# k turned by VectorE in 32 by 32 blocks instead of by TensorE, in a fused attention and MLP kernel

### Which function is being tuned?

```python
def _attn_ref(q, k, v, f_logit):
    f = 1.0 / (1.0 + np.exp(-f_logit))
    for t in range(S):
        state = f[:, :, t, :, None] * state + np.einsum('bhd,bhe->bhde', k[:, :, t], v[:, :, t])
        y[:, :, t] = np.einsum('bhd,bhde->bhe', q[:, :, t], state)
...
xn = x / np.sqrt(np.mean(x * x, axis=-1, keepdims=True) + 1e-06) * rms_g      # 3072 x 384
g = xn @ w_gate                                                               # 384 x 1536
x = (g * sigmoid(g) * (xn @ w_val)) @ w_out                                   # back to 384
return np.maximum(x @ w_in, 0.0) ** 2 @ w_out2                                # 384 x 2048, and back
```

### What does the change do?

From unit 8 on (`by_blocks`) the transposes on TensorE and the copy on ScalarE are left out. VectorE turns the key tile of the next unit with sixteen operations, each of 32 partitions by four pairs by 32 elements, eight in gap 5 behind the scaling of x and eight in gap 6. `new_state` waits for the second eight, and the wait ahead of the second MLP's first down product is for other semaphores.

```diff
+        def by_blocks(u):
+            return u >= 2 * B
...
                 pe.wait_ge(v_loaded[u % IN], 16 * (u // IN + 1))
-                pe.wait_ge(kgn_copied, u + 1)
+                if by_blocks(u):
+                    pe.wait_ge(k_blocks, 2 * (u - 2 * B) + 2)
+                else:
+                    pe.wait_ge(kgn_copied, u + 1)
...
                         turn_x(u)
-                        if u + 1 < UNITS:
+                        if not by_blocks(u + 1):
                             turn_k(u + 1)
...
-                            pe.wait_ge(kgn_copied, UNITS)
+                            pe.wait_ge(kgn_copied, 2 * B)
+                            pe.wait_ge(kv_added, UNITS - B)
...
                     if at == 6:
-                        if u + 1 < UNITS:
+                        if not by_blocks(u + 1):
                             copy_kgn(u + 1)
                         split_x(u)
...
+            def turn_blocks(u, rows):
+                dve.wait_ge(k_gated, u + 1)
+                dve.wait_ge(kv_made, u)
+                for i in rows:
+                    for j in range(P // 32):
+                        block = nc.vector.transpose(
+                            kgn[bass.ts(j, 32), :].rearrange("p (a n) -> p a n", a=PAIRS)[:, :, bass.ts(i, 32)],
+                            cols(u, KEY)[bass.ts(i, 32), :].rearrange("p (a n) -> p a n", a=PAIRS)[:, :, bass.ts(j, 32)])
+                block.then_inc(k_blocks, 1)
...
                     if at == 5:
                         scale_x(u)
+                    if at >= 5 and by_blocks(u + 1) and u + 1 < UNITS:
+                        turn_blocks(u + 1, range(2 * (at - 5), 2 * (at - 5) + 2))
```

More of the change, by code:

```diff
@@ L153, in fused @@
         scores_made, scores_masked = sem("scores_made"), sem("scores_masked")
-        k_turned, kgn_copied = sem("k_turned"), sem("kgn_copied")
+        k_turned, kgn_copied, k_blocks = sem("k_turned"), sem("kgn_copied"), sem("k_blocks")
         y_made, kv_made, kv_added = sem("y_made"), sem("kv_made"), sem("kv_added")
```

### Where does the old version spend its time?

One profiled execution on the slowest core, in us unless ns is written; L12 is line 12 of the kernel. 1 busy time (PEld: TensorE's weight loads), 2 busy tenths in 40 slices (PEclk: granted clock), 3 DMA queues, 4 the chain that ended last, 5 costly groups with the idle time before them and its releaser, 6 DMA issues.

```text
span 956.2 us, 16457 instructions
## 1 busy us (share of the span) xinstructions
PE 937.4 (98%) x7015; PEld 779.5 (82%) x7015; DVE 422.9 (44%) x670; ACT 360.3 (38%) x632; POOL 170.8 (18%) x189
## 2 busy tenths in 40 slices
PE   8998999999999999999999999999999999999996
PEld 7788888888888888888888888888888888888885
DVE  6687735544453554444322254334333343343332
ACT  4555434333333433343233353233333333333332
POOL 1247403121211113031104441001010010010000
PEclk9899999999999999999999999999999999999999
DMA  9741213212111223020023330010110200200101
GB/s 338 280 138 59 75 40 122 83 58 90 59 58 58 91 59 111 4 90 1 1 83 99 99 116 1 34 34 1 33 33 1 67 1 1 66 1 1 34 1 36
DMA packets 34719, 61.08 MB, mean 64 GB/s; under 512 B 2768, under 2 KB 20816, under 8 KB 34640
## 3 DMA queue, kind: packets, MB, share of 16 engines
q1 hardware_dynamic: 34208, 59.88, 19.1%
q10 hardware_dynamic: 432, 0.10, 0.1%
HBM read 50.53 MB, written 9.44 MB: 63 GB/s over the span
## 4 chain that ended last, share of the span: by engine, by line
PE 95%; DVE 2%; issue 1%; POOL 1%; ACT 0%; POOLq 0%; DVEq 0%
PE bank L456 30%; PE bank L495 20%; PE bank L572 20%; PE bank L477 15%; PE bank L370 2%; PE bank L399 1%; PE bank L355 1%; PE bank L384 1%; PE bank L404 1%; PE bank L421 1%; PE bank L430 1%; DVE att L775 1%; PE bank L449 1%; POOL fqk L922 0%; PE bank L473 0%
## 5 line engine op out<-in xcount | busy, mean ns | idle before, releaser
L456 PE MATMUL bank<-xp,wts 128*128 128x512 f32 (+1 forms) x1350 | 308.3, 380 | 0.0
L456 PEld LDWEIGHTS bank<-xp,wts 128*128 128x128 f32 x1350 | 240.6, 188 | 46.0
L572 PE MATMUL bank<-xp,wts 128*128 128x512 f32 x864 | 211.4, 389 | 0.0
L495 PE MATMUL bank<-hp,wts 128*128 128x512 f32 x864 | 211.1, 389 | 0.0
L636 ACT CAST hp<-hp_raw 128x512 fp32r<-128x512 f32 (+1 forms) x171 | 104.2, 609 | 240.7 <-DVE hp_raw L892 152.5
L495 PEld LDWEIGHTS bank<-hp,wts 128*128 128x128 f32 x864 | 162.2, 188 | 33.7
L572 PEld LDWEIGHTS bank<-xp,wts 128*128 128x128 f32 x864 | 162.2, 188 | 33.7
L831 DVE TENSOR_TENSOR hp<-hp_raw,hp 128x512 fp32r<-128x512 f32 (+1 forms) x171 | 125.1, 731 | 93.2 <-ACT hp L636 93.1
L477 PE MATMUL bank<-hp,wts 128*128 128x512 f32 (+1 forms) x675 | 160.3, 382 | 0.0
L913 DVE TENSOR_TENSOR hp_raw<-act_out 128x512 f32<-128x512 f32 x96 | 81.6, 850 | 177.6 <-ACT act_out L715 177.6
L477 PEld LDWEIGHTS bank<-hp,wts 128*128 128x128 f32 x675 | 120.9, 190 | 23.0
(11 more groups left out here) (71 smaller groups left out, 602.0 us busy)
## 6 DMA issues: line engine op xcount, KB each, us to landing
fqk<-in_qkf SPq DMA_DIRECT2D x24, 512.0 KB, 5.0
vn<-in_vt SPq DMA_DIRECT2D x24, 288.0 KB, 5.2
wts_raw<-in_w SPq DMA_DIRECT2D x12, 576.0 KB, 10.0
fqk<-in_qkf SPq DMA_DIRECT2D x24, 260.0 KB, 4.6
fqk<-in_qkf SPq DMA_DIRECT2D x24, 256.0 KB, 3.3
wts_raw<-in_w SPq DMA_DIRECT2D x16, 384.0 KB, 3.4
x2d<-x2s SPq DMA_DIRECT2D x6, 768.0 KB, 5.0
xp_raw<-x2d SPq DMA_DIRECT2D x6, 768.0 KB, 4.2
```

The costliest lines, as they stand in the source:

```text
L456: mm = nc.tensor.matmul(banks[bank][:, 0:tokens.size], wts[:, slot, wpart, bass.ts(t, P)], xp[c % 2][:, xpart, t, tokens], start=(i == 0), ...
L495: mm = nc.tensor.matmul(banks[ACC2[t]][:], wts[:, 2 * j + 1, wpart, bass.ts(t, P)], hp[(N1 + m) % HS][:, hpart, :], start=(j == 0 and i == 0),
L572: mm = nc.tensor.matmul(banks[UP2[m % 4]][:], wts[:, 2 * j, wpart, bass.ts(t, P)], xp[g % 2][:, xpart, t, :], start=(i == 0), stop=(i == 3 ...
```

### What were the times without the change?

| what | before |
|---|---|
| time, median of 3 runs | 954.84 us (954.8 to 957.52) |
| profiled execution, its time and its span | 957.91 us, 956.2 us |
| mean granted TensorE clock | 0.993 of full speed |
| TensorE matmuls busy | 937.4 us, 98% of the span |
| TensorE weight loads busy | 779.5 us, 82% |
| VectorE busy | 422.9 us, 44% |
| ScalarE busy | 360.3 us, 38% |
| GpSimd busy | 170.8 us, 18% |
| chain of waits that ended last | TensorE 95%, VectorE 2%, issue 1%, GpSimd 1% |

### Faster or slower?

New time over old: 0.9951, so close to no change.

The changed kernel takes 950.96 us (median of 10 runs, 946.97 to 952.16) and the kernel before, run beside it, 954.77 us (median of 10, 952.37 to 957.52). The ratio is 0.9951 with a 95% interval of 0.9935 to 0.9966, so the change saves 0.49% (0.34% to 0.65%): 4.7 us, between 3.2 and 6.2 us. This ratio is estimated from all the runs; it isn't the quotient of the two medians, which lie 3.8 us apart. The profiled execution took 949.54 us with a span of 947.6 us.

The account below looks back on a forecast made before the run. From unit 8 on TensorE bounds the kernel, busy for 98% of the span; 16 x 0.40 us saved, nothing added by VectorE: 954.84 - 6.4 = 948.4 us. Predicted 948.5 us, range 946.0 to 952.0 us.

Parts of the forecast that it names:

- ScalarE's copy was off the path: From unit 8 on, the ScalarE copy that goes with the transposes was off the path, so its removal adds no saving.
- The price of a transpose on TensorE: Four transposes a unit removed from TensorE: between 0.35 and 0.44 us, taken as 0.40 us, 6.4 us over 16 units.
- The price of a block on VectorE: Each of sixteen added VectorE operations a unit, 32 partitions by 128 elements: 0.29 us at most, eight near 2.3 us.
- nothing of the addition reaches the path: VectorE's sixteen operations end 0.8 us before the new state at the tightest place; other units have more room: cost nothing.
- slack used up at 0.34 us an operation: At the tightest place, the 0.8 us before the new state is gone if one VectorE block takes 0.34 us.
- The rival: VectorE blocks take 0.5 us, delaying new states, some 1.5 us in 12 units: about 966 us; chance of slower 0.10.

### Why was the prediction right, and where it was off?

The prediction said 948.5 us (946.0 to 952.0), a saving of 6.4 us, faster by over 0.3% with a chance of 0.83. The measured median is 950.96 us, inside the range, and the saving is 4.7 us (3.2 to 6.2). Between two points of the traces that enclose the change, the scores of unit 7 and those of unit 23 (units 8 to 23 are the ones changed), it is 5.8 us. That this is so near 6.4 us is in part luck: the transposes gave 0.3 us more than the prediction took, and a wait that it put at nothing took 0.9 us back.

**The main cause.** From unit 8 on TensorE sets the time, and it no longer makes four transposes a unit. That is worth 0.42 us a unit: with k not turned at all in these 16 units, the time from the scores of unit 7 to those of unit 23 is 6.72 us shorter, and the kernel took 949.18 us. When the transposes were put back beside VectorE's blocks, with ScalarE's copy still away, the time from the scores of unit 7 to those of unit 23 was 348.12 us, exactly that of the kernel before, and the ratio 0.9996. So all of the gain is TensorE's time; ScalarE's copy was off the path, as the prediction said.

**The price of a transpose on TensorE.** The prediction took 0.40 us for four, between 0.35 us from the start of the first to the start of what follows and 0.44 us from their spacing of 0.11 us. The runs show 0.42. The duration of a row is no price here: each transpose lasts 0.27 us in the profile, and four would make 1.1 us; only the distance between starts is given back. The Trainium skill, "TensorE: Matmul & The Clock Gate", section "Part 4: PE-mode transpose", gives about 275 ns for a 128 by 128 transpose inside a kernel, beside a bf16 figure in isolation. The trace agrees for the duration, here in f32 (273 ns at the median for k, 271 ns for x), and shows that it isn't what one more transpose costs in a full pipe, which is 0.42 / 4 = 0.105 us.

**The price of a block on VectorE.** The prediction had 0.29 us at most from rows of other operations on 8 and 192 elements; the measured mean is 302 ns, and eight take 2.50 us instead of 2.3. For the sixteen of a unit that is 0.4 us more, which mattered, as told below. The Trainium skill, "VectorE: DVE Perf Modes", section "Rules for kernel authors", sends 128 by 128 transposes to TensorE where PSUM will do as the destination. Here sixteen blocks cost VectorE 5.0 us a unit against 0.42 us on TensorE, and the kernel is still faster, because VectorE has idle time at these places and TensorE has none.

**The step that failed** is "nothing of the addition reaches the path". The prediction found 0.8 us between the end of the blocks and the new state (the product of v with the turned k, on TensorE), at that product's old start. Two things of about equal size used it up. First, the change moves that start 0.42 us nearer: the transposes stood between the scaling of x, behind which the blocks start, and the new state that reads them. From the start of the scaling to the new state it was 6.63 us before, and 6.63 - 0.42 = 6.21 us are left. Second, the blocks end 6.23 us after that start (404.69 to 410.92), where the prediction's sum gives 5.8: sixteen of them take 5.0 us, not 4.6. Nothing is left for the 0.15 us that pass between the end of the last block and the start of the new state. So the new state of units 9, 13, 17 and 21 starts 0.17 us late and is followed by the next product 0.05 us later than usual, the next unit's step saves about 0.2 instead of 0.42 us, and that makes 6.72 - 5.80 = 0.9 us. By these numbers either one alone would have done no harm, and a run shows it for the slower blocks: with the transposes back on TensorE they end 0.38 us ahead of the new state. The prediction had its slack used up at 0.34 us an operation; an estimate from these numbers is 0.30 us, since (0.8 - 0.42 - 0.15) / 16 is 0.014 us above its 0.29. With the first eight blocks moved one gap ahead, and nothing else changed, all 16 units save 0.42 us, 6.72 us together. That kernel took 948.15 us; 0.9 of the 2.8 us between its median and the changed kernel's are shown to be the edit's, and the rest is within the scatter.

**The rest of the difference** between the 5.8 us on the path and the 4.7 us from the times isn't shown to be the change's. The 5.8 us lie within the interval, and runs of the same kernel scatter by 5 us. In the traces that scatter arises in the first 110 us, where both kernels do the same: in part where the granted clock differs, and in part (1.33 us between these two kernels) in the first 11 us, where it reads 1.00 in both and the cause stays open.

**The rival** was that blocks of 0.5 us would cost the kernel some 12 us. The blocks weren't that slow, so it didn't come true, but the runs show that its mechanism is real. With each block made twice (0.5 us for a pair) the kernel took 1006.17 us: the new state of twelve units waited, 31.6 us in all, and the mean granted clock was 0.95 between the scores of units 7 and 23, where it is 1.00 in the changed kernel. The prediction's 966 us for an operation of 0.5 us would have been far too low: it took 1.5 us a unit for the delay, which was 2.8 us (33.8 us in twelve units), and it left out the clock, some 20 us.

### What carries over to other kernels?

When work moves off the bounding engine, and it stood between what starts its replacement and what reads the result, the reader comes nearer by the time saved: subtract the saving, and the time from the last operation to its reader's start (0.15 us here), from the slack before comparing it with the new engine's work. Look at the tightest unit, not at the mean busy share. Price work on a pipelined engine by the distance between starts, and place its replacement as early as its input allows. For changes below 1% compare start times between two points of the trace around the change: here, where the granted clock was 1.00 between them, they repeat to 0.01 us, while whole runs scatter by 5 us.

### What did the runs show of the hardware that wasn't expected?

- Block operations follow one another every 0.31 us (eight in 2.50 us) when each has another source block, and every 0.25 us (sixteen in 4.04 us) when each source block is transposed twice in a row, into two tiles. Why is not settled.
- With every block made twice, TensorE stood idle twelve times for 2.0 to 3.1 us. It ran at a granted clock of 0.50 (1.2 GHz) behind eleven of these waits and at 1.00 behind the last, of 2.0 us. Over the 394 us that hold the first eleven waits the mean was 0.95, and 1.00 in the kernels without those waits. Other waits of 2.0 us were not spared; why this one was is not settled.
- The opening of the kernel differs between executions: the first 64 matmuls took 10.20 us in the profiled run of the kernel before and 8.87 us in that of the changed one, with the same work and a granted clock of 1.00 in both. The cause stays open.
